# Float32 matmuls for scores and weighing in an attention plus two-MLP kernel, Q and K turned unsplit

## What was changed

Q, K and V are no longer split. Q and K are loaded with both heads side by side, so that one transpose of 128 columns turns both heads of a block: three pieces for a pair (Q, K and the last 64 rows) in place of seven. The scores of a head are float32 matmuls over the 64 partitions of that head, one for each half of 288 columns. Turned probabilities are copied once, in float32: blocks 0 to 2 by ScalarE, 3 and 4 by VectorE. The weighing gathers four tiles (two of each head) into a group of 256 columns a head, and the other five into one of 320; for each block it issues two float32 matmuls, each with one head's 64 columns of V as weights, which write partitions 0 to 63 and 64 to 127 of one bank.

```diff
     ORDER = [(0, 0), (0, 1), (1, 0), (1, 1), (0, 2), (0, 3), (1, 2), (1, 3), (2, 0)]
 
 
-    HALF_OF = [(0, 0), (0, P), (1, 0), (1, P), (2, 0), (2, P), (3, 0), (3, P), (4, 0)]
-    HALVES = 5
+    GROUP_OF = [0, 0, 0, 0, 1, 1, 1, 1, 1]
+    GROUPS = 2
+    WIDE = 2 * P + REM
     RING = 3
-    UNITS = 7
-    UNIT_AT = {0: 0, 1: 1, 2: 2, 4: 3, 6: 4, 7: 5, 8: 6}
-
-    FIRST_PART = [8, 8, 8, 9, 9]
+    UNITS = 3
+    UNIT_AT = {0: 0, 2: 1, 4: 2}
+
+    WEIGH_AT = {3: (0, 0, 0, 2), 4: (1, 0, 2, 4), 5: (2, 0, 4, 5), 8: (0, 1, 0, 2), 0: (1, 1, 2, 4), 1: (2, 1, 4, 5)}
...
-        q_s = place(att, "q_s", [P, 2, 2, NB, 3, D], F32R)
-        k_s = place(att, "k_s", [P, 2, 2, NB, 2, D], F32R)
-        v_h = place(att, "v_h", [P, 2, NB, 2 * D], F32R)
-        v_l = place(att, "v_l", [P, 2, NB, 2 * D], F32R)
...
-        q_t = place(att, "q_t", [P, 2, 2, 2, FULL * P + P], F32R)
-        k_t = place(att, "k_t", [P, 2, 2, S], F32R)
...
+        q_raw = place(att, "q_raw", [P, 2, NB, 2, D])
+        k_raw = place(att, "k_raw", [P, 2, NB, 2, D])
...
+        q_t = place(att, "q_t", [P, 2, FULL * P + P])
+        k_t = place(att, "k_t", [P, 2, S])
...
+        v_raw = place(att, "v_raw", [P, 2, 2, NB, D])
+        x_sb = place(att, "x_sb", [P, 2, WIDE])
...
-        p_h = place(att, "p_h", [P, 2, NB, 2 * P], F32R)
...
+        p_t = [place(att, "p_t0", [P, 2, NB, 2 * P]), place(att, "p_t1", [P, 2, NB, WIDE])]
...
+            def load_side(dst, src, p, loaded):
+
+                for h in range(2):
+                    sp.dma_start(dst[:, 0:FULL, h, :], src[p, h, 0:FULL * P, :].rearrange("(p t) d -> p t d", t=FULL))\
+                        .then_inc(loaded, 16)
+                sp.dma_start(dst[0:REM, FULL, :, :],
+                             src[p, :, FULL * P:S, :].rearrange("h p d -> p h d")).then_inc(loaded, 16)
+
...
-            def split_q(d, e, h):
...
-                need(pool, qk_turned, 2 * UNITS, d, UNITS * (e - 1))
-                hi(q_s[:, e, h, :, 0, :], q_raw[:, h, :, :], q_split)
-                need(pool, q_split, 8, d, 4 * e + 2 * h + 1)
...
-            def repeat_q(d, e, h):
...
-            def split_k(d, e, h):
...
-            def split_v(d, e, h):
...
             pool.wait_ge(tau_made, 2)
-            body(0)
-            pool.wait_ge(k_split, 8)
-            pool.wait_ge(v_split, 4)
-            with pool.Fori(1, BODIES1) as d:
-                body(d)
+            bodies(pool, BODIES1, body)
             body(BODIES1)
...
-            def split_first(dst_h, dst_l, src, n, split):
-                dve.tensor_copy(dst_h, src).then_inc(split, 1)
-                dve.wait_ge(split, n + 1)
-                dve.tensor_tensor(dst_l, src, dst_h.bitcast(F32), ALU.subtract).then_inc(split, 1)
...
-            def lo_turned(d, m, u):
...
-                need(dve, hi_done, 2 * BODY, d, 2 * m + u + 1)
-                dve.tensor_tensor(p_l[:, r, b0:b0 + n, off:off + P],
-                                  ps[:, 0:n * P].rearrange("p (b n) -> p b n", b=n),
-                                  p_h[:, r, b0:b0 + n, off:off + P].bitcast(F32), ALU.subtract).then_inc(lo_done, 1)
+            def copy_b(d, m):
+                need(dve, x_summed, 2 * GROUPS, d, summed_before(m))
+                need(dve, turned, 2 * BODY, d, 2 * m + 2)
+                dve.tensor_copy(p_at(m, 3, NB), turned_as(m, turn_b, 2)).then_inc(b_copied, 1)
...
-            def hi_turned(d, m):
...
+            def copy_a(d, m):
+                need(act, x_summed, 2 * GROUPS, d, summed_before(m))
...
                 need(act, turned, 2 * BODY, d, 2 * m + 1)
-                act.activation(p_h[:, r, 0:3, off:off + P], turn_a[:, 0:3 * P].rearrange("p (b n) -> p b n", b=3),
-                               ACT.Copy).then_inc(hi_done, 1)
-                need(act, turned, 2 * BODY, d, 2 * m + 2)
-                act.activation(p_h[:, r, 3:5, off:off + P], turn_b[:, 0:2 * P].rearrange("p (b n) -> p b n", b=2),
-                               ACT.Copy).then_inc(hi_done, 1)
+                act.activation(p_at(m, 0, 3), turned_as(m, turn_a, 3), ACT.Copy).then_inc(a_copied, 1)
 
...
                 need(act, scored, BODY, d, TILES * (e - 1))
-                main = bank[:, 0:FULL * P]
-                h, part = u // 3, u % 3
-                if u < 6 and part < 2:
-                    at = P * h
-                    ins = act.activation(q_t[:, e, part, h, at:at + FULL * P], main, ACT.Copy, scale=q_scale[:, :])
-                elif u < 6:
-                    ins = act.activation(k_t[:, e, h, 0:FULL * P], main, ACT.Copy)
+                if u == 0:
+                    ins = act.activation(q_t[:, e, 0:FULL * P], bank[:, 0:FULL * P], ACT.Copy, scale=q_scale[:, :])
+                elif u == 1:
+                    ins = act.activation(k_t[:, e, 0:FULL * P], bank[:, 0:FULL * P], ACT.Copy)
                 else:
-                    act.activation(q_t[:, e, :, 0, FULL * P:S],
-                                   bank[:, 0:2 * REM].rearrange("p (o n) -> p o n", o=2), ACT.Copy,
-                                   scale=q_scale[:, :])
-                    act.activation(q_t[:, e, :, 1, REM:2 * REM],
-                                   bank[:, 2 * REM:4 * REM].rearrange("p (o n) -> p o n", o=2), ACT.Copy,
-                                   scale=q_scale[:, :])
-                    ins = act.activation(k_t[:, e, :, FULL * P:S],
-                                         bank[:, 4 * REM:6 * REM].rearrange("p (h n) -> p h n", h=2), ACT.Copy)
+                    for h in range(2):
+                        rows, at = slice(D * h, D * h + D), FULL * P + REM * h
+                        act.activation(q_t[rows, e, at:at + REM], bank[rows, 0:REM], ACT.Copy, scale=q_scale[rows, :])
+                    ins = act.activation(k_t[:, e, FULL * P:S], bank[:, REM:2 * REM], ACT.Copy)
                 ins.then_inc(qk_copied, 1)
 
...
             def copy_x(d, m):
-                g = group(m)
-                need(act, half_summed, 2 * HALVES, d, HALVES * (m // TILES) + half_done(m) + 1)
-                need(act, x_stored[g % 2], 48, d, 16 * (g // 2 + 1))
-                w = width(g)
-                for h in range(2):
-                    rows = slice(D * h, D * h + D)
-                    act.activation(x_sb[rows, g % 2, 0:w], x_bank[rows, w * h:w * h + w], ACT.Copy)\
-                        .then_inc(x_copied, 1)
+                g, n = GROUP_OF[m % TILES], GROUPS * (m // TILES)
+                need(act, x_summed, 2 * GROUPS, d, GROUPS + n + g + 1)
+                need(act, x_stored[g], 32, d, 16 * (m // TILES + 1))
+                act.activation(x_sb[:, g, 0:width(g)], x_bank[:, 0:width(g)], ACT.Copy).then_inc(x_copied, 1)
 
...
             def turn_qk(d, e, i):
                 u, bank = unit_of(d, e, i)
...
-                    if u == 0:
-                        need(pe, q_split, 8, d, 4 * e + 4)
-                    if u == 1:
-                        need(pe, q_repeated, 4, d, 2 * e + 2)
-                    if u == 2:
-                        need(pe, k_split, 8, d, 4 * e + 4)
-
-                def source(h, part, t, rows):
-
-                    if part == 2:
-                        return k_s[0:rows, e, h, t, :, :].rearrange("p a d -> p (a d)").bitcast(F32)
-                    return q_s[0:rows, e, h, t, part:part + 2, :].rearrange("p a d -> p (a d)").bitcast(F32)
-
-                if u < 6:
+                if u == 0:
+                    need(pe, q_loaded[e], 48, d, 48)
+                if u == 1:
+                    need(pe, k_loaded[e], 48, d, 48)
+
+                if u < 2:
+                    raw = (q_raw, k_raw)[u]
                     for t in range(FULL):
-                        ins = pe.transpose(bank[:, P * t:P * t + P], source(u // 3, u % 3, t, P), ident[:, :])
+                        ins = pe.transpose(bank[:, P * t:P * t + P], raw[:, e, t, :, :].rearrange("p h d -> p (h d)"), ident[:, :])
                 else:
                     pe.sem_inc(waits_met, 1)
-                    for n, (h, part) in enumerate([(0, 0), (0, 1), (1, 0), (1, 1), (0, 2), (1, 2)]):
-                        ins = pe.transpose(bank[:, REM * n:REM * n + REM], source(h, part, FULL, REM),
+                    for n, raw in enumerate((q_raw, k_raw)):
+                        ins = pe.transpose(bank[:, REM * n:REM * n + REM], raw[0:REM, e, FULL, :, :].rearrange("p h d -> p (h d)"),
                                            ident[0:REM, 0:REM])
                 ins.then_inc(qk_turned, 1)
 
...
-            def weigh(d, m, part):
...
-                    need(pe, x_copied, 12, d, 6 * pair + 2 * (hf // 2))
...
-                for i, (b, v, p) in enumerate(jobs):
-                    if (i >= FIRST_PART[hf]) != part:
-                        continue
-                    ins = pe.matmul(x_bank[:, at:at + n], v[:, e, b, :], p[:, r, b, 0:n],
...
+            def weigh(d, m, g, b0, b1):
+
+                pair = m // TILES
+                e = pair % 2
```

(179 more changed lines are left out.)

43 lines of the change are left out of this document (1 added, 42 removed).

## The program it belongs to

```python
scores = scale * np.matmul(q, k.transpose(0, 1, 3, 2))
thresh = np.max(scores, axis=-1, keepdims=True) - tau
scores = np.where(scores >= thresh, scores, -1000000000.0)
scores = scores - np.max(scores, axis=-1, keepdims=True)
attn = np.exp(scores)
attn = attn / (np.sum(attn, axis=-1, keepdims=True) + 1e-09)
out = np.matmul(attn, v)
...
h = x @ w_in                      # first MLP, 512 -> 2048 -> 512
g = np.where(h >= 1, h, np.where(h <= -1, 0.0, (h + 1) ** 2 / 4))
x = g @ w_out
...
h = x @ w2_in                     # second MLP, 512 -> 1024 -> 512
e = np.exp(h - np.max(h, axis=-1, keepdims=True))
solu = h * e / (np.sum(e, axis=-1, keepdims=True) + 1e-9)
ln = (solu - mean(solu)) / np.sqrt(var(solu) + 1e-6) * g_ln
y = ln @ w2_out
```

## Baseline

| | |
|---|---|
| time, median of 3 | 1031.84 us (1031.73 to 1032.74) |
| span of the profiled execution | 1031.4 us |
| TensorE matmul busy | 1002.6 us (97%) |
| VectorE, ScalarE, GpSimd busy | 595.3, 499.8, 540.6 us |
| chain that ended last, by engine | TensorE 93%, VectorE 3%, ScalarE 2% |
| attention | from the start to about 405 us |

### Its profile

How to read it: one execution, slowest core, us unless ns; L and a number is a source line. 1 busy time by engine, 2 the same in 40 slices (tenths; PEclk the granted TensorE clock), 3 DMA queues, 4 the chain that set the end, 5 groups by cost and what they waited for, 6 DMA issues and landing times.

```text
span 1031.4 us, 22363 instructions
## 1 busy us (share of the span) xinstructions
PE 1002.6 (97%) x7120; PEld 947.6 (92%) x7120; DVE 595.3 (58%) x1473; ACT 499.8 (48%) x1093; POOL 540.6 (52%) x834
## 2 busy tenths in 40 slices
PE   4999999999999998999999999999999999999998
PEld 4999999999999988999999999999999988888886
DVE  5899999999999996552323232323233554344443
ACT  3777777777777776442323332323332433222231
POOL 4777777777777795864333333333347332332321
PEclk9899999999999999999999999999999999999999
DMA  3121212122121342000001010102012211111101
GB/s 92 42 68 46 73 46 66 57 80 79 48 66 46 105 124 74 1 25 24 24 24 31 18 36 9 44 2 76 0 37 84 90 50 51 42 43 49 41 31 31
DMA packets 56409, 50.88 MB, mean 49 GB/s; under 512 B 15152, under 2 KB 47920, under 8 KB 56368
## 3 DMA queue, kind: packets, MB, share of 16 engines
q1 hardware_dynamic: 42608, 36.19, 12.0%
q10 hardware_dynamic: 13760, 14.16, 4.1%
HBM read 36.18 MB, written 14.16 MB: 49 GB/s over the span
## 4 chain that ended last, share of the span: by engine, by line
PE 93%; DVE 3%; issue 2%; ACT 2%; POOL 0%; DMA 0%; ACTq 0%; DVEq 0%; SPq 0%; POOLq 0%
PE rows_ps L1142 19%; PE bank_d L1092 12%; PE rows_ps L1197 10%; PE rows_ps L1108 9%; PE turn_a L1161 5%; PE turn_b L1161 5%; PE bank_d L1161 5%; PE bank_c L1161 5%; PE bank_d L1219 5%; PE bank_c L1219 5%; PE turn_a L1070 4%; PE bank_c L1058 4%; PE turn_b L1074 2%; DVE probs L642 2%; PE turn_a L1207 1%
## 5 line engine op out<-in xcount | busy, mean ns | idle before, releaser
L404 POOL TENSOR_TENSOR act_l<-gate,act_h 128x288 fp32r<-128x288 f32 x128 | 103.3, 807 | 225.3 <-ACT act_h L924 225.3
L704 DVE TENSOR_TENSOR gate<-rows_ps,half_relu 128x288 f32<-128x288 f32 x128 | 58.6, 458 | 265.3 <-ACT half_relu L920 265.3
L1142 PE MATMUL rows_ps<-x_h,wi_h 128*128 128x288 f32 x512 | 151.5, 296 | 0.5 <-issue 0.5
L1142 PE MATMUL rows_ps<-x_h,wi_l 128*128 128x288 f32 x512 | 151.2, 295 | 0.0
L1142 PE MATMUL rows_ps<-x_l,wi_h 128*128 128x288 f32 x512 | 150.5, 294 | 0.0
L445 POOL TENSOR_SCALAR probs<-probs,row_inv 128x576 f32<-128x576 f32 x144 | 108.0, 750 | 62.8 <-DVE row_inv L655 62.4
L924 ACT ACTIVATE act_h<-gate 128x288 fp32r<-128x288 f32 x128 | 57.0, 445 | 153.8 <-PE bank_d L1161 89.9
L1108 PE MATMUL rows_ps<-k_t,q_t 128*128 128x288 f32 x640 | 114.9, 306 | 7.8 <-DVE probs L642 6.8
L920 ACT ACTIVATE half_relu<-rows_ps,halves 128x288 f32<-128x288 f32 x128 | 64.1, 501 | 119.9 <-PE rows_ps L1142 119.6
L636 DVE TENSOR_REDUCE row_max<-rows_ps 128x1 f32<-128x576 f32 x144 | 108.6, 754 | 20.4 <-PE rows_ps L1108 17.6
L1092 PE MATMUL bank_d<-p_h,v_h 128*128 128x256 f32 (+1 forms) x400 | 117.9, 295 | 1.5 <-ACT x_sb L862 0.4
(11 more groups left out here) (154 smaller groups left out, 2688.5 us busy)
## 6 DMA issues: line engine op xcount, KB each, us to landing
stage<-in_moe_w_in SPq DMA_DIRECT2D x24, 256.0 KB, 2.8
x_raw<-x_scratch SPq DMA_DIRECT2D x8, 576.0 KB, 3.9
x_scratch<-x_sb ACTq DMA_DIRECT2D x8, 576.0 KB, 3.1
q_raw<-in_q SPq DMA_DIRECT2D x16, 256.0 KB, 2.8
k_raw<-in_k SPq DMA_DIRECT2D x16, 256.0 KB, 3.0
v_raw<-in_v SPq DMA_DIRECT2D x16, 256.0 KB, 2.6
x_scratch<-x_sb ACTq DMA_DIRECT2D x32, 128.0 KB, 1.8
wo_raw<-in_moe_w_out SPq DMA_DIRECT2D x8, 512.0 KB, 4.1
```

Of the source, the lines that this page charges most:

```text
L404: pool.tensor_tensor(dst, src, rounded.bitcast(F32), ALU.subtract).then_inc(done, 1)
L1142: ins = pe.matmul(rows_ps[:, 0, m % 2, 0:CH], w[:, t, P * f:P * f + P], x[:, e, t, :], start=(i == 0), stop=(i == len(jobs) - 1))
```

## Forecast, written ahead of the run

TensorE alone was taken to set attention's pace: 2.4 us a tile against 2.61, 0.2 x 144 = 30 us saved, plus some 5 us at the start, likeliest 997 us; no range was given, only about 1058 us for the other side.

## On the chip

Slower: a run takes 8.6% more time than it did.

The kernel became slower: 1122.91 us, median of 4 runs (1117.49 to 1134.43), against 1031.78 us before; ratio 1.0863, 95% interval 1.082 to 1.0907. The profiled execution took 1115.6 us, 84.2 us more than the one before.

What follows compares the result with a forecast made beforehand.

Steps and rivals of the forecast that it cites:

- The failed step: In attention: score, maximum, exponential and mask pass in 3.7 us for two tiles; tiles without weighing follow no faster than about 1.85.
- A second term: TensorE's work for an attention tile: scores 1.0 us, weighing 0.55 and turning, 2.22 us with output halves side by side.
- Weighing at 0.55 us a tile: In attention's weighing: 1.1 us a tile one after another, 0.55 if a block's two halves run side by side.
- The changes of shape: On TensorE in attention: the skill's page says a mode change drains TensorE; no row showed it, no size was given.
- The start: At the kernel's start, first scores waited 9 us after Q's landing for splits, turns and copies; some 5 us saved.
- The way to the other side: In attention's weighing: the halves run in turn, a tile takes 2.8 to 2.9 us, about 1058 us; nearly two in five.

## Afterwards

### Why the prediction was wrong

The forecast was 2.4 us a tile and 997 us, from TensorE's work alone. The main cause of the slowdown: a float32 score of 64 rows and 128 columns takes 1.16 to 1.25 us a tile in place of 0.57 (1.25 in place of 0.81 where it starts behind a wait, as float32r scores of the same shape showed), and it lies in a loop that is one tile long. VectorE takes a tile's maximum and only then the mask of the tile before; the next score waits for that mask, since scores have two buffers. A score of 1.25, a maximum of 0.67 and a mask of 0.83 follow one another: 2.82 us with handovers, where short tiles took 2.4 to 2.6 before. With the mask put ahead of the maximum and nothing else changed, these tiles fell to 2.38 to 2.52 us and the kernel from 1118.4 (the median without the longest of its four runs) to 1061.3 us. In the kernel before, the same swap made 1036.9 of 1032.6 us: with short scores the order had cost nothing.

- **The failed step: that a tile's score, maximum, exponential and mask pass in 3.7 us for two tiles, so that a tile without weighing can follow after 1.85 us.** It counted the dependences of one tile and shared them between two buffers. The order of VectorE's own instructions ties neighbouring tiles together, so that the buffers do not overlap there. The maximum of one tile, the mask of the one before and one score make a whole turn of the loop, 2.82 us.
- **A second term was too small: a tile of TensorE's work, put at 2.22 us, is 2.66.** From the pieces of the chain: scores 1.17 (1.0 was taken), weighing 0.63 (0.55), turning the probabilities 0.70 (0.55), turning Q and K 0.16 (0.12). Before, they made 2.50. So at full clock the float32 scores eat what weighing and turning give back. With the loop opened, pairs ran at 24.5 us, TensorE nearly throughout the chain, against 23.6 before. For 144 tiles the 0.44 us make some 63 of the 121 us between the forecast and 1118.4; the swap of the two operations took off 57.1.
- **Weighing at 0.55 us a tile, if the two halves of a block run side by side: the price was near, the reason was another, so the price was luck.** With all matmuls of one half ahead of those of the other, four still take 1.02 us and the kernel 1110.5 us. What overlaps is the two records of one matmul with 64 columns of weights: there they start at most 20 ns apart, a score's at least 241 ns. A float32 matmul of 256 columns costs 0.255 us with 64 columns of weights; one of 288 columns costs 0.58 to 0.62 with 128. The Trainium skill ("FP8 and Floating Point Precision", TensorE Precision Notes) gives four passes to true float32: before, a float32r matmul of 288 columns took 0.13 us (0.53 for four) and one of 256 columns 0.119, so 0.58 for 288 columns agrees for 128 columns of weights, while 0.255 for 256 columns with 64 columns of weights is the time of about two, and differs.
- **The clock was left out.** Waiting 0.3 to 0.9 us in most short tiles, TensorE fell to 1.2 GHz again and again: granted 0.83 between 100 and 200 us, where the kernel before had 1.00. When identity transposes filled the waits, the kernel took 1096.3 us: some 22 us were the clock's. The 57.1 us of the swap hold a part of this too, since TensorE then waits less.
- **The changes of shape were seen and not priced.** Three transposes take 0.48 us behind a matmul of 64 rows or 64 columns, and 0.33 behind other transposes. The Trainium skill's page "TensorEngine Tiling (Array Packing)", Key Properties, says that a change of tiling mode drains TensorE; the 0.15 us agrees with it.
- **The start, put at 5 us:** the first maximum came 1.5 us earlier. Without the splits the first score began 3.1 us earlier, though Q's data was there only at 9.5 us (7.7 before); and it took 2.28 us in place of 0.80.
- **The way to the other side** (the halves run in turn, weighing at 1.1 us a tile, 1058 us) was not what happened either: weighing took 0.63, and the time lies 60 us beyond it.
- **Left open.** With float32r scores, which leave out their precision, the kernel took 1059.6 us, its undisturbed pairs 23.05 us and its clock 0.962; that this low clock too comes from TensorE's waiting was not tried. Nor were the 6 us tried that the last pair but one takes beyond an undisturbed pair: there the trace shows a division waiting for a piece of the first MLP's weights, held in SyncE's queue behind the new load of V.

### What to carry to other kernels

Before an operation is made longer, walk the whole loop that holds it, through the program order of each engine and not only through the data: an order that is harmless while the operation is short can put it in series with everything else. When the engine that set the pace begins to wait, add the price of its clock: here some 22 us of 87. And an engine freed of work (GpSimd lost 131 us of busy time, ScalarE 91) is worth nothing where it did not set the pace.

### What the runs showed of the hardware

- A float32 matmul leaves two records. With 64 columns of weights they start at most 20 ns apart, and it cost 0.255 us for 256 columns, alternating between output halves or not; with 128 columns of weights they start at least 241 ns apart, and it cost 0.58 to 0.62 for 288, with 64 rows used.
- Three transposes took 0.48 us behind matmuls of 64 rows or 64 columns, 0.33 behind transposes of the full 128 by 128.
- In the first pair the clock's row reads 1.00, while scores take 2.25 us where they take 1.23 later: there the length of the matmuls tells which level TensorE ran at, and the row does not.
- With less TensorE work a kernel was no faster: with the mask ahead of the maximum 1061.3 us at a clock of 0.992, with shorter scores besides 1062.9 us at 0.957.
